# Logits in three loads, tiles 1 to 4 exponentiated ahead of the mixing, tile 1's first products in PSUM, and a first sigmoid ahead of weight splits

### Which function is being tuned?

```python
# mixing: 8 heads of 24 numbers, 7 taps
w = exp(weight_gen - max(weight_gen, -1)); w = w / (sum(w, -1) + 1e-9)
x = einsum('bshk,bskhg->bshg', w, last_seven_tokens_of(x))
# first MLP, 192 -> 1536 -> 192
x = (1 / (1 + exp(-(x @ w_gate))) * (x @ w_val)) @ w_out1
# second MLP, 192 -> 2048 -> 192
h = x @ w_in
out = (h * cos(h)) @ w_out2
```

### What does the change do?

- The logits come in three loads: tile 0, then tiles 1 to 4, then the rest; the second is issued right behind the x of tile 0. The exponentials are taken in four groups: tile 0, tiles 1 to 4, 5 to 9, 10 to 15.
- The maximum and the shift of tiles 1 to 4 stand on DVE ahead of tile 0's products, and their exponential on ACT ahead of the first weight splits. Groups 2 and 3 are shifted in steps 6 and 7 of tiles 2 and 3, and exponentiated in step 10 of the same tiles, between the sigmoid and the high part.
- Tile 1's sum, reciprocal and normalisation stand ahead of tile 0's low parts; its first two products follow the swaps. They read a copy of the weights in PSUM, the first product goes to PSUM, and the sum of the two moves it to SBUF. `down` of a tile's step 0 waits for that sum.
- ACT takes the first three sigmoids ahead of the splits of weight chunk 1, two at a time behind each.
- PE's warm-up products start at `att` 7 instead of 9.

```diff
-EARLY = 3 * HT
-WARM_AT = 9
-GROUPS = ((0, 3), (3, 9), (9, TILES))
+WARM_AT = 7
+GROUPS = ((0, 1), (1, 5), (5, 10), (10, TILES))
...
+        prob_next = acc[:, 2, 0:HT * TAPS].rearrange("p (a k) -> p a k", k=TAPS)
+        mixed_next = mixed_first
...
@@ sync
+            load_logits(0)
             load_x_start(0)
+            load_logits(1)
             sp.wait_ge(logits_in[0], 16)
             load_w1(0)
             load_x_start(1)
             load_w1(1)
-            sp.dma_start(gen_sb[:, first:], gen_v[:, first:]).then_inc(logits_in[1], 16)
+            load_logits(2)
...
@@ scalar
-            nc.scalar.activation(tapw[:, 0:EARLY, :], tapw[:, 0:EARLY, :], ACT.Exp).then_inc(exp_done, 1)
+            exp_of(0)
+            exp_of(1)
             for f in range(CH):
                 split_w1_hi(f)
             split_wo1_hi(0)
...
-            for f in range(CH, 2 * CH):
-                split_w1_hi(f)
-            step1(0, 0, 0)
-            split_wo1_hi(1)
-            step1(0, 0, 1)
-            step1(0, 0, 2)
+            step1(0, 0, 0, extra=lambda: (split_w1_hi(4), split_w1_hi(5)))
+            step1(0, 0, 1, extra=lambda: (split_w1_hi(6), split_w1_hi(7)))
+            step1(0, 0, 2, extra=lambda: split_wo1_hi(1))
+
+            def exp_among_steps(group):
+                exp_of(group)
                 bring_table(ACT.Sigmoid, 2)
...
-                                  9: lambda: split_wo1_hi(2)},
-                     after_then={1: lambda: exp_of(1)})
-            segment1(1, 1, after={11: lambda: exp_of(2)})
-            with act.Fori(1, PAIRS - 1) as i:
+                                  9: lambda: split_wo1_hi(2)})
+            segment1(1, 1)
+            segment1(2, 0, extra={10: lambda: exp_among_steps(2)})
+            segment1(3, 1, extra={10: lambda: exp_among_steps(3)})
+            with act.Fori(2, PAIRS - 1) as i:
...
@@ vector, mix_op
+                next_one = isinstance(t, int) and t == 1 and o < 8
...
                 elif o == 3:
+                    normal = tsum[:, :].unsqueeze(2).to_broadcast([P, HT, TAPS])
+                    if next_one:
+                        nc.vector.tensor_tensor(prob_next, rows, normal, ALU.mult)
+                    ins = nc.vector.tensor_tensor(prob[:, :, :], rows, normal, ALU.mult)
                 elif o == 4:
-                    dve.wait_ge(tx_done, t)
-                    wait_x(t, parity)
-                    ins = product(mixed, 0)
+                    wait_x(t, parity)
+                    if next_one:
+                        ins = product(mixed_next, 0)
+                    else:
+                        dve.wait_ge(tx_done, t)
+                        ins = product(mixed, 0)
+                elif o == 7 and next_one:
+                    dve.wait_ge(tx_done, t)
+                    ins = nc.vector.tensor_tensor(mixed[:, :, :], mixed_next, tap_a[:, :, :], ALU.add)
...
-            mix_in_first = {0: (5, 6), 1: (7, 8), 2: (9,), 3: (10, 11), 4: (12,), 5: (13,), 6: (14, 15), 7: (16,)}
+            mix_in_first = {0: (6,), 1: (7,), 2: (8,), 3: (9, 10), 4: (11,), 5: (12, 13), 6: (14,), 7: (15, 16)}
...
@@ vector, start
             nc.vector.tensor_tensor(prob[:, :, :], tapw[:, 0:HT, :], normal, ALU.mult).then_inc(prob_copied, 1)
+            maximum(1)
+            shift(1)
...
             nc.vector.tensor_tensor(mixed[:, :, :], mixed_first, shared[0], ALU.add).then_inc(att, 4)
+            dve.wait_ge(exp_done, 2)
+            for o in range(4):
+                mix_op(1, 1, o)
             transposed_lo(0, 0, 2)
...
-            for o in range(5):
-                mix_op(1, 1, o)
+            mix_op(1, 1, 4)
+            mix_op(1, 1, 5)
             for f in range(LAG1):
                 step1(0, 0, f)
 
-            segment1(0, 0, extra={10: lambda: maximum(1)}, then={0: lambda: shift(1)})
-            segment1(1, 1, extra={6: lambda: maximum(2), 9: lambda: dve.wait_ge(exp_done, 2),
-                                  10: lambda: shift(2)})
-            dve.wait_ge(exp_done, 3)
-            with dve.Fori(1, PAIRS - 1) as i:
+            segment1(0, 0)
+            segment1(1, 1)
+            segment1(2, 0, extra={6: lambda: maximum(2), 7: lambda: shift(2)})
+            segment1(3, 1, extra={6: lambda: maximum(3), 7: lambda: shift(3),
+                                  9: lambda: dve.wait_ge(exp_done, 3)})
+            dve.wait_ge(exp_done, 4)
+            with dve.Fori(2, PAIRS - 1) as i:
...
@@ tensor, down1
+                if f == 0:
+                    pe.wait_ge(att, ATT_OPS + 8)
                 pe.wait_ge(lo1, t * F1 + (f + 1))
```

More of the change, by code:

```diff
@@ L152, in mix_and_mlps @@
         w2_raw = raw[:, 0:TWOS * KS * P].rearrange("p (r k n) -> p r k n", r=TWOS, k=KS)
-        logits_in = [sem("logits_first_in"), sem("logits_rest_in")]
+        logits_in = [sem("logits_first_in"), sem("logits_next_in"), sem("logits_rest_in")]
         x_in = [sem("x_even_in"), sem("x_odd_in")]
@@ L204, in _, with load_logits @@
         def _(sp):
-            first = EARLY * TAPS
             gen_sb = tapw[:, :, :].rearrange("p a k -> p (a k)")
-            sp.dma_start(gen_sb[:, 0:first], gen_v[:, 0:first]).then_inc(logits_in[0], 16)
+            def load_logits(n):
+                first, last = (GROUPS[n][0] * HT * TAPS, (GROUPS[n] if n < 2 else GROUPS[-1])[1] * HT * TAPS)
+                sp.dma_start(gen_sb[:, first:last], gen_v[:, first:last]).then_inc(logits_in[n], 16)
             def load_x_start(t):
@@ L513, in _, with exp_of @@
             bring_table(ACT.Exp, 0)
-            act.wait_ge(shifted, 1)
-            nc.scalar.activation(tapw[:, 0:EARLY, :], tapw[:, 0:EARLY, :], ACT.Exp).then_inc(exp_done, 1)
+            def exp_of(group):
+                a, b = (tile * HT for tile in GROUPS[group])
+                act.wait_ge(shifted, group + 1)
+                nc.scalar.activation(tapw[:, a:b, :], tapw[:, a:b, :], ACT.Exp).then_inc(exp_done, 1)
+            exp_of(0)
+            exp_of(1)
             for f in range(CH):
@@ L568, in mix_op @@
                 rows = tapw[:, bass.ds(t * HT, HT), :]
+                next_one = isinstance(t, int) and t == 1 and o < 8
                 def product(dst, k):
                     return nc.vector.tensor_tensor(heads(dst[:, :, 0:D]), heads(xs[:, parity, k:k + TJ, :]),
-                                                   tap_weights(k), ALU.mult)
+                                                   tap_weights(k, prob_next if next_one else prob), ALU.mult)
                 def add(src):
@@ L586, in mix_op @@
                 elif o == 3:
-                    ins = nc.vector.tensor_tensor(prob[:, :, :], rows,
-                                                  tsum[:, :].unsqueeze(2).to_broadcast([P, HT, TAPS]), ALU.mult)
+                    normal = tsum[:, :].unsqueeze(2).to_broadcast([P, HT, TAPS])
+                    if next_one:
+                        nc.vector.tensor_tensor(prob_next, rows, normal, ALU.mult)
+                    ins = nc.vector.tensor_tensor(prob[:, :, :], rows, normal, ALU.mult)
                 elif o == 4:
+                    wait_x(t, parity)
[5 more added lines that the diff above has]
+                elif o == 7 and next_one:
                     dve.wait_ge(tx_done, t)
-                    wait_x(t, parity)
-                    ins = product(mixed, 0)
+                    ins = nc.vector.tensor_tensor(mixed[:, :, :], mixed_next, tap_a[:, :, :], ALU.add)
                 elif o == 5:
@@ L756, in maximum @@
                 a, b = (tile * HT for tile in GROUPS[group])
-                dve.wait_ge(logits_in[min(group, 1)], 16)
+                dve.wait_ge(logits_in[min(group, 2)], 16)
                 nc.vector.tensor_reduce(tmax[:, 0:b - a], tapw[:, a:b, :], AX.X, ALU.max).then_inc(max_done, 1)
```

### What did one profiled run look like?

The page is one execution under the profiler, slowest core; times in us unless marked ns, Lnnn a source line. Parts: engine busy times, 40 slices in busy tenths (PEclk is TensorE's granted clock), DMA queues, the critical chain, the costliest instruction groups (busy, mean ns, idle before and its releaser), DMA issues.

```text
span 1241.3 us, 28491 instructions
## 1 busy us (share of the span) xinstructions
PE 1201.8 (97%) x10792; PEld 1031.6 (83%) x10792; DVE 916.4 (74%) x1392; ACT 743.2 (60%) x1261; POOL 370.9 (30%) x299
## 2 busy tenths in 40 slices
PE   4998999999999999999999999999999999999997
PEld 3777888888888888888887889989889889999986
DVE  7997888888888888888657666666666666666664
ACT  4455454444544444444558777767777777777774
POOL 5300000000000000000135555555555555555554
PEclk9999999999999999999999999999999999999999
DMA  9313220122211222111502221221122122112200
GB/s 221 106 37 98 82 82 31 53 82 82 82 35 47 82 82 82 46 43 45 153 27 77 65 64 51 63 63 42 34 63 63 51 63 63 48 28 63 64 6 22
DMA packets 29152, 80.52 MB, mean 65 GB/s; under 512 B 2501, under 2 KB 17475, under 8 KB 28993
## 3 DMA queue, kind: packets, MB, share of 16 engines
q1 hardware_dynamic: 29120, 80.08, 22.5%
HBM read 49.40 MB, written 18.87 MB: 55 GB/s over the span
## 4 chain that ended last, share of the span: by engine, by line
PE 45%; issue 26%; POOL 20%; DVE 3%; DMA 2%; SPq 1%; ACT 1%; POOLq 1%; DVEq 0%
PE up L844 29%; POOL gl L361 20%; PE acc L848 16%; DMA raw<-in_moe_w_out_dram 1%; SPq L232 1%; DMA xS<-xT 1%; DVE hid L668 1%; PE up L902 1%; DVE gl L684 1%; POOLq L357 0%; DVE mixed L575 0%; ACT hid L438 0%; DMA tapw<-in_weight_gen_dram 0%; DVE tap_b L571 0%; SPq L224 0%
## 5 line engine op out<-in xcount | busy, mean ns | idle before, releaser
L361 POOL TENSOR_TENSOR gl<-hid,gh 128x512 fp32r<-128x512 f32 x256 | 326.2, 1296 | 249.6 <-ACT gh L481 249.6
L844 PE MATMUL up<-xS,w1h 64*128 64x512 f32 x1152 | 237.3, 388 | 0.7 <-DVE mixed L575 0.7
L708 DVE SCALAR_TENSOR_TENSOR tapw<-up,tapw 128x512 f32<-128x512 f32 x256 | 165.7, 684 | 94.7 <-ACT tapw L474 94.6
L716 DVE TENSOR_TENSOR hid<-tapw,up 128x512 f32<-128x512 f32 x256 | 164.3, 683 | 78.4 <-ACT tapw L488 78.3
L474 ACT ACTIVATE tapw<-up 128x512 int32<-128x512 f32 x256 | 139.2, 596 | 129.2 <-PE up L844 129.2
L438 ACT ACTIVATE hid<-up 128x512 f32<-128x512 f32 x192 | 115.0, 599 | 163.6 <-PE up L844 163.6
L451 ACT ACTIVATE gh<-hid 128x512 fp32r<-128x512 f32 x192 | 121.5, 633 | 146.2 <-DVE hid L668 146.1
L844 PE MATMUL up<-xT,w1h 64*128 64x512 f32 x1152 | 194.7, 389 | 4.2 <-DVE hid L668 3.2
L848 PE MATMUL acc<-gh,wo 64*128 64x512 f32 x1152 | 195.4, 390 | 2.6 <-DVE y_a L618 2.6
L668 DVE TENSOR_TENSOR hid<-hid,up 128x512 f32<-128x512 f32 x192 | 131.3, 684 | 75.8 <-ACT hid L438 74.5
L353 POOL TENSOR_TENSOR w2l<-raw,w2h 128x384 fp32r<-128x384 f32 x8 | 8.1, 1016 | 572.4 <-ACT w2h L379 572.4
(11 more groups left out here) (98 smaller groups left out, 2008.8 us busy)
## 6 DMA issues: line engine op xcount, KB each, us to landing
xs<-in_x_dram SPq DMA_DIRECT2D x14, 960.0 KB
first_mlp_out<-outs SPq DMA_DIRECT2D x16, 768.0 KB, 3.3
xT<-first_mlp_out SPq DMA_DIRECT2D x16, 768.0 KB, 4.8
xS<-first_mlp_out SPq DMA_DIRECT2D x32, 384.0 KB, 7.0
xS<-xT SPq DMA_DIRECT2D x30, 384.0 KB, 4.9
out_dram<-outs SPq DMA_DIRECT2D x16, 384.0 KB, 2.6
raw<-in_moe_w_in_dram SPq DMA_DIRECT2D x16, 96.0 KB, 2.6
xs<-in_moe_w_out_dram SPq DMA_DIRECT2D x1, 1536.0 KB, 8.4
```

The source lines that it names most:

```text
L361: nc.gpsimd.tensor_tensor(gl[:, r, :], hid[:, r, :], gh[:, r, :], ALU.subtract).then_inc(lo2, 1)
L708: nc.vector.scalar_tensor_tensor(fracs[:, r % 2, h, :], two(up, r)[:, h, :], QUARTER, turns[:, h, :], op0=ALU.add, op1=ALU.subtract).then_ ...
L716: nc.vector.tensor_tensor(two(hid, r)[:, h, :], fracs[:, r % 2, h, :], two(up, r)[:, h, :], ALU.mult).then_inc(prod2_done, 1)
L844: return nc.tensor.matmul(up[:, bank, :], w[low][rows, k, cols], x_part[rows, u, part, :], start=n == 0, stop=n == PASSES - 1)
```

### How fast was the old version?

| | before |
|---|---|
| median of 3 runs | 1242.74 us (1241.5 to 1247.24) |
| the profiled execution | 1243.27 us, span 1241.3 us |
| PE busy | 1201.8 us (97%) |
| DVE busy | 916.4 us (74%) |
| ACT busy | 743.2 us (60%) |
| POOL busy | 370.9 us (30%) |

### What was expected?

PE, busy 97% of the span, was taken to set the time, with only waits and the start winnable. Terms 1.5 + 2.6 - 0.8 = 3.3 us took 1242.7 to 1239.4 us, range 1235.5 to 1244.5.

### What happened to the run time?

New time over old: 1.0021, so close to no change.

| | before | changed |
|---|---|---|
| median of 20 runs each | 1243.67 us (1241.5 to 1247.24) | 1246.5 us (1241.65 to 1248.64) |
| ratio to before, 95% interval | | 1.0021 [1.0013, 1.0030], or +2.6 us |
| the profiled execution | 1243.27 us, span 1241.3 us | 1246.49 us, span 1244.5 us |
| PE busy | 1201.8 us | 1200.6 us |

A forecast was written before the change was run, and what follows sets the result against it.

The forecast's parts named there:

- Two such blocks now stand in step 10 ... I charge 0.4 us each.: Step 10 of tiles 2 and 3: each exponential with table loads delays a sigmoid about 2 us, mostly covered; 0.4 us each.
- So the first product starts about 1 us later.: At the start: some 1.3 us won on tile 0, 2.2 us added by four more tiles ahead of its products.
- That removes most of the 2.50 us wait and the slow products behind it.: In PE's first steps: moving the first sigmoid and DVE's taps removes most of this wait; 1.5 us won with later start.
- Part comes back as a wait for the mixing.: Until tile 1's transposes: DVE, nearly full and one tap further behind, returns part of the start's gain; no separate size.
- PE waited 2.63 us; this goes.: PE's wait while the second group's exponential and two table loads held ACT about 4.1 us; 2.6 us won.
- The wait for the swap ... stays.: PE's 3.16 us wait in the first 115 us: follows the second MLP's weight load and remains, nothing won.

### Why was the prediction wrong?

Forecast were 1239.4 us, 3.3 us less than the 1242.7 known then; the kernel became 2.6 us slower (ratio 1.0021, interval 1.0013 to 1.0030). The main cause is the logits half of the change: three loads, four groups, and their maxima, shifts and exponentials in new places. Alone it makes the kernel 3.7 us slower than before (1.0030, interval 1.0019 to 1.0041); the other half alone, tile 1's products in PSUM with the early sigmoids and warm-up, makes it 2.1 us faster (0.9983, interval 0.9970 to 0.9997). Of what the logits half loses, one placement is shown by itself: with the maximum and the shift of the two later groups in steps 8 and 9 instead of 6 and 7, the kernel came back to the time of before (1.0001, interval 0.9992 to 1.0010), 2.5 us less than changed. The forecast had the order half about right and the logits half wrong: read by its terms, it gave the order half some 2.5 us to win (1.5, counted after a start 1 us later) and the logits half 0.8 (2.6 won at tile 1's exponential, 0.8 charged for the later ones, 1 us of late start).

Point by point:

- *"Two such blocks now stand in step 10 ... I charge 0.4 us each."* The failed step. The charge went to the exponential on ACT, and that costs nothing: with the groups' maximum and shift, two DVE operations, moved to steps 8 and 9 and the exponentials left in step 10, PE idled 0.05 and 0.26 us in the two 20 us windows around them. The operations that feed it were not charged at all, and the forecast looked for waits in the first 115 us alone. In steps 6 and 7 DVE already owes the last taps of the next tile, whose transposes PE takes in step 8; the maximum and the shift, 2.6 to 3.1 us together, stand ahead of the last tap, and PE waited 1.11 and 1.57 us there, at 139.7 and 180.2 us.
- *"So the first product starts about 1 us later."* The mis-sized term: it started 5.36 us later (22.50 to 27.86). The 1.3 us to be won on tile 0 came (its softmax weights were normalised at 7.11 us instead of 8.42). The two operations on tiles 1 to 4 were counted at 1.1 us each (they took 1.08 and 2.48), but not their input. The logits of tiles 1 to 4 took 8.9 us to land, and DVE stood idle 3.82 us for them; their load was issued behind tile 0's x, and the first weights behind both. Nor is it only the operations: with both left out the first product still came at 27.41 us in the profiled execution, because ACT waited 5.89 us for the first weight chunk, and at 25.76 us in a second kernel without them (a wait of 5.63 us). That chunk was first split at 13.64 us before the change, 14.67 with the old loads and the new start order, and between 16.5 and 21.0 in all six profiles with the new loads.
- *"That removes most of the 2.50 us wait and the slow products behind it."* Right, and more: from the first `up` to the first `down` product PE took 13.7 us before and 8.7 after. The 5.0 us won, an estimated 1.7 of them from the clock (0.72 from 30 to 36 us before, 1.00 after), hid the late start up to that point.
- *"Part comes back as a wait for the mixing."* Right in kind: 2.32 us at tile 1's transposes, where 0.16 stood. It comes with the start order, since the kernel with that half alone shows 2.34 us too and the one with the logits alone 0.17.
- *"PE waited 2.63 us; this goes."* Right. The wait is absent from the changed kernel and from the logits alone, and back at 2.62 us with the start order alone.
- *"The wait for the swap ... stays."* Right, 3.52 us for the DMA that writes `xS` from `xT`; but the clock behind it matters too. From the end of that wait to 116 us TensorE's granted clock was 0.59 in the changed profile (6.51 us) and 0.69 before (5.57 us). By these shares 2.67 and 1.73 us of full-clock time were lost, 0.94 us more.

In the spans the sum is: 2.5 us later at tile 1's transposes, 0.9 us earlier behind the swap, then 2.7 us of waits at tiles 3 and 4 and 0.9 us of clock, 2.7 in all, where tile 4's transposes come 3.2 us later and the second MLP 3.3: 0.5 to 0.6 us are not placed. The place of the clock's fall differs between profiles, so its 0.9 us are this execution's and not shown for the others.

What stays open: how much of the late start would be saved by another order of the loads (none was tried with the new groups), and why x and the weights land as late as they do. The first weights have 224 KB more of logits ahead of them, at the 201 GB/s that the changed profile moved in its first 30 us an estimated 1.1 us, and their first split came 2.9 to 7.4 us later than before. Tile 0's x has less ahead of it than before (112 KB of logits instead of 336), and yet DVE waited for it until 9.66 to 11.61 us where the maximum and the shift did not stand ahead; before, it was there at 8.72, and with the old loads and the new start order DVE waited for it until 9.54. With the two operations behind tile 0's first products (1.0015, 1.0003 to 1.0026) or left out (1.0007, 0.9995 to 1.0019), the times overlap the changed kernel's, so that the share of the start in the 2.6 us is read from profiles alone.

### What carries over to other kernels?

When a block of work is moved, charge every engine that feeds it, not only the one with the long operation: here 4 us on ACT were free and 2.6 us on DVE were not, because DVE had a deadline two steps on. Work moved ahead of the first step also needs its data ahead of the first step: put the landing time of each load into the sum, and ask what queues behind it. A gain and a loss in the same stretch cover each other in the total; running each half of a change alone told them apart.

### What did the runs show of the hardware?

The same shift of 128x896 took 2.48 us in the changed profile and 1.09 in two others. In the changed profile POOL's sum of two taps had begun at 12.17 us, the shift was issued at 12.44, and it was done at 14.92, 0.95 us behind POOL's end. In the kernel that differs only in the later groups' maximum and shift (steps 8 and 9) the shift came first; there it took 1.09 us, and POOL's sum took 2.61 us instead of 1.80. Timeline of POOL in the changed kernel, then of DVE and POOL in the other:

```profile
12.17 1.80 POOL L352 TENSOR_TENSOR hid<-hid 128x768 f32<-128x768 f32 x1
```

```profile
13.14 1.09 DVE L783 TENSOR_TENSOR tapw<-tapw,y_a 128x896 f32<-128x896 f32 x1
...
13.30 2.61 POOL L352 TENSOR_TENSOR hid<-hid 128x768 f32<-128x768 f32 x1
```

The Trainium skill's page "SBUF — State Buffer", section "SBUF: two separate sides", says that VectorE and GpSimd share a pair of SBUF ports under an exclusive lock, which a VectorE operation with two SBUF inputs also takes against a GpSimd operation that reads SBUF, and that the later one blocks until the first has ended. The traces agree: the one that started first kept its 1.80 or 1.09 us, and the other was longer by about the overlap (1.39 us for 1.53, 0.81 for 0.93).

An earlier warm-up did not keep the clock up. With the maximum and the shift left out and the warm-up at `att` 7 (begun after the seventh of the mixing's counted operations), PE's transposes ended at 21.8 us and its first product started at 27.41, with 4.06 us of idle between them; the granted clock of the next window was 0.58 (the columns end with the clock, the DMA share and GB/s):

```profile
24.00:27.00 3.00, 0.00 (x0) 0.00 (x0) 1.33 (x5) 2.96 (x8) 3.00 (x4) 1.00 1.06 172
27.00:30.00 3.00, 2.59 (x12) 2.12 (x14) 2.87 (x6) 0.89 (x2) 0.71 (x2) 0.58 1.01 251
```

A later one did not either: with the warm-up at `att` 9 and the later groups in steps 8 and 9, PE waited 3.23 us ahead of its first product at 25.76 us, and the clock from 27 to 30 us was 0.60. In the changed kernel, with the warm-up at 7 and a wait of 1.29 us, it stayed at 1.00. So in these three profiles the first products met the level of 1.2 GHz behind the two longer waits; that the place of the warm-up decides is not shown.
